# A fused convolution, gated layer and ELU layer: all TensorE products cut to 64 rows, in two streams through the lower and the upper half of the array

**Profiler page.** One profiled execution on the slowest core, in us unless ns is written; L12 is line 12 of the kernel. 1 busy time (PEld: TensorE's weight loads), 2 busy tenths in 40 slices (PEclk: granted clock), 3 DMA queues, 4 the chain that ended last, 5 costly groups with the idle time before them and its releaser, 6 DMA issues.

```text
span 1291.5 us, 16691 instructions
## 1 busy us (share of the span) xinstructions
PE 1272.9 (99%) x5440; PEld 1022.0 (79%) x5440; DVE 919.9 (71%) x1503; ACT 604.3 (47%) x1053; POOL 94.5 (7%) x84
## 2 busy tenths in 40 slices
PE   5999999999999999999999999999999999999998
PEld 4878888888888888888888888888888888888886
DVE  7887677676766767677676776767767677676776
ACT  4545445354453544545354453544535445354454
POOL 3740000000000000000000000000000000000000
PEclk9999999999999999999999999999999999999999
DMA  5210000000000000000000000000000000000000
GB/s 173 90 36 17 13 16 0 29 0 12 16 0 29 0 12 16 7 22 0 12 16 12 16 0 12 16 12 16 0 12 16 12 16 0 18 10 12 1 13 13
DMA packets 10367, 23.50 MB, mean 18 GB/s; under 512 B 1392, under 2 KB 3440, under 8 KB 10352
## 3 DMA queue, kind: packets, MB, share of 16 engines
q1 hardware_dynamic: 10208, 23.31, 5.8%
q10 hardware_dynamic: 144, 0.01, 0.0%
HBM read 17.02 MB, written 6.29 MB: 18 GB/s over the span
## 4 chain that ended last, share of the span: by engine, by line
PE 98%; DVE 1%; DMA 0%; ACT 0%; issue 0%; DVEq 0%
PE hid L209 58%; PE z_acc_a L209 13%; PE y_acc_a L209 11%; PE z_acc_b L209 9%; PE y_acc_b L209 7%; DVE mixed L476 1%; DMA cw<-conv_w 0%; DVE gw L493 0%; ACT curve L353 0%; DVE mixed L473 0%; DVE hidden L534 0%; DVE hidden L556 0%; DVE z_out L525 0%; DVE h_split L500 0%; DVE ys L485 0%
## 5 line engine op out<-in xcount | busy, mean ns | idle before, releaser
L353 ACT ACTIVATE curve<-hid 128x512 f32<-128x512 f32 x448 | 267.8, 598 | 644.5 <-PE hid L209 644.1
L209 PE MATMUL hid<-xs,gw 128*128 128x512 f32 x1800 | 449.1, 395 | 0.0
L209 PEld LDWEIGHTS hid<-xs,gw 128*128 128x128 f32 x1800 | 337.9, 188 | 82.1
L209 PE MATMUL hid<-ys,ew 128*128 128x512 f32 x1200 | 318.8, 395 | 0.0
L500 DVE TENSOR_TENSOR h_split<-hidden,h_split 128x512 fp32r<-128x512 f32 x448 | 314.6, 702 | 0.1
L534 DVE TENSOR_TENSOR hidden<-hid,curve 128x512 f32<-128x512 f32 x192 | 132.4, 690 | 205.9 <-ACT curve L353 205.9
L358 ACT CAST h_split<-hidden 128x512 fp32r<-128x512 f32 x448 | 274.3, 612 | 4.7 <-DVE hidden L556 4.7
L209 PEld LDWEIGHTS hid<-ys,ew 128*128 128x128 f32 x1200 | 225.3, 188 | 54.8
L553 DVE TENSOR_SCALAR below<-curve 128x512 f32<-128x512 f32 x256 | 114.9, 449 | 145.1 <-ACT curve L353 145.0
L209 PE MATMUL z_acc_a<-h_split,ew 128*128 128x512 f32 x720 | 206.8, 395 | 0.0
L556 DVE SCALAR_TENSOR_TENSOR hidden<-hid,below 128x512 f32<-128x512 f32 x256 | 177.1, 692 | 8.8
(11 more groups left out here) (54 smaller groups left out, 329.0 us busy)
## 6 DMA issues: line engine op xcount, KB each, us to landing
x_in<-x_windows SPq DMA_DIRECT2D x16, 518.0 KB, 3.3
raw_g<-g_weights SPq DMA_DIRECT2D x12, 352.0 KB, 3.2
out<-z_out SPq DMA_DIRECT2D x16, 256.0 KB, 2.1
raw_e<-e_weights SPq DMA_DIRECT2D x16, 224.0 KB, 2.5
out<-z_out SPq DMA_DIRECT2D x16, 128.0 KB, 2.3
x_in<-x_windows SPq DMA_DIRECT2D x2, 259.0 KB, 2.9
cw<-conv_w ACTq DMA_DIRECT2D x1, 7.0 KB, 3.0
```

The lines of the kernel that those rows point to most:

```text
L209: last = nc.tensor.matmul(acc[:], stationary, moving, start=start and n == 0, stop=stop and n == len(pairs) - 1)
L353: nc.scalar.activation(curve[:, t % 2], source[:], func).then_inc(curve_done, 1)
```

**Old kernel.**

- median of 3 runs: 1294.11 us (1293.17 to 1294.13)
- profiled execution, its own time: 1293.33 us
- its span, first to last instruction: 1291.5 us
- PE (matmul) busy: 1272.9 us, 99%
- PEld (weight load) busy: 1022.0 us, 79%
- DVE, ACT, POOL busy: 919.9, 604.3, 94.5 us

**Reference program.**

```python
x = causal_filter(x, softmax(weight))                    # (8192, 192)
y = (sigmoid(x @ w_gate) * (x @ w_val)) @ w_out          # 192 -> 1536 -> 192
h = y @ w_in                                             # 192 -> 2048
out = where(h > 0, h, exp(min(h, 0)) - 1) @ w_out2       # 2048 -> 192
```

**Patch.** Every matmul but the last twenty now has 64 contraction rows. Two streams are issued alternately: LOW (partitions 0 to 63) and UP (64 to 127). Each of their matmuls writes 128 columns into a bank of its own.

- Hidden sums: 192 rows x 3 products are 9 matmuls of 64 rows (`hid_mm`). In G, LOW makes the gate and UP the value of the same tile; in E, LOW makes the even and UP the odd tile of a pair. For this the features are kept a second time with halves exchanged (`xs` and `ys` get six parts instead of three, 4 and 5 being the exchanged ones, filled by SBUF-to-SBUF DMAs, `swap_x`, `swap_y`), and weight columns are laid out anew on the host (`halves`).
- Shares: each of the five matmuls is one of 64 rows in UP and one in LOW, into the same bank at different times (`share_mm`). In a step, LOW issues 9 hidden matmuls and then the shares, UP the shares first and then 9 hidden matmuls. New semaphores (`up_a_done`, `up_b_done`, `low_a_done`) keep the two streams apart in a bank.
- Order: step t of G holds the shares of tile t-2. Step p of E holds those of pair p-2. Steps 0 and 1 of an E phase hold one G tile's shares each (14 matmuls a stream), the other E steps two tiles' (19); of the G steps after an E phase, 0 and 1 hold two E tiles' shares each (19), the other ten one (14). `LAG` is gone.
- In G, `hi_part(t)` and `lo_part(t)` now come in tile t's own turn; in E still one tile later.
- Smaller: the opening is ordered anew (it starts at `x_hi`), weights come as 576 columns per G tile (was 704) and 768 per E pair (was 2 x 448), `take_y` of block 0 reads `z_acc`, the last four tiles' shares run as 20 full matmuls.

```diff
-                product(acc, [(hi(w, t, part), inp[:, 0]), (hi(w, t, part), inp[:, 1]),
-                              (lo(w, t, part), inp[:, 0])], True, False)
-                return product(acc, [(hi(w, t, part), inp[:, 2]), (lo(w, t, part), inp[:, 2])], False, True)
+            def hid_mm(rows, acc, w, inp, s):
+                part, kind = divmod(s, 3)
+                at = P * part + (MAIN + HALF if kind == 2 else 0)
+                features = (0, 4, 2)[part] + (1 if kind == 1 else 0)
+                return nc.tensor.matmul(acc[:], w[rows, at:at + P], inp[rows, features],
+                                        start=s == 0, stop=s == HID - 1)
...
+            def share_mm(rows, shares, k, step):
+                tiles = len(shares)
+                kind = k % 3 if k < 3 * tiles else 3 + (k - 3 * tiles) % 2
+                share = shares[k // 3 if k < 3 * tiles else (k - 3 * tiles) // 2]
...
+                if rows is UP:
+                    if kind == 0:
+                        pe.wait_ge(lo_done, share.done)
+                    if begins == "a":
+                        wait(pe, low_a_done, step - 3)
+                    if begins == "b":
+                        wait(pe, share_done, shares[0].done - 1)
...
+                else:
+                    if begins == "a":
+                        pe.wait_ge(up_a_done, step - 2)
+                    if begins == "b":
+                        pe.wait_ge(up_b_done, step - 2)
...
             def e_phase(base, step, n, prev, inp=ys, acc=z_acc):
...
+                for p in range(PAIRS):
+                    if p > 1:
+                        shares = [e_tile_share(2 * p - 4 + h, base, acc) for h in range(2)]
+                    elif prev == "G":
+                        shares = [g_tile_share(NG - 2 + p, base - NG, y_acc)]
...
+                    count = 5 * len(shares)
+                    for s in range(HID + count):
+                        if s < HID:
+                            mm = hid_mm(LOW, low, ew[:, p], inp, s)
+                            if s == HID - 1:
+                                mm.then_inc(hid_done, 1)
+                        else:
+                            share_mm(LOW, shares, s - HID, step + p)
+                        if s < count:
+                            share_mm(UP, shares, s, step + p)
+                        else:
...
+                            mm = hid_mm(UP, up, ew[:, p], inp, s - count)
+                            if s == count + HID - 1:
+                                mm.then_inc(hid_done, 1)
...
@@ scalar, e_phase
                 for t in range(NE):
                     bend(base, t, ACT.Exp, hid[t % 4])
-                    hi_part(base, t - 1)
+                    if t or prev == "E":
+                        hi_part(base, t - 1)
@@ vector, e_phase
-                    lo_part(base, t - 1)
+                    if t or prev == "E":
+                        lo_part(base, t - 1)
@@ sync
+            def swap_x(j, inp=xs):
+                sp.wait_ge(x_ready, 2 * j + 1)
+                sp.dma_start(inp[LOW, 4:6].bitcast(F32), inp[UP, 0:2].bitcast(F32)).then_inc(x_swapped, 16)
+                sp.dma_start(inp[UP, 4:6].bitcast(F32), inp[LOW, 0:2].bitcast(F32)).then_inc(x_swapped, 16)
...
             with sp.Fori(0, LOOPS) as i:
                 sp.wait_ge(tap_done, (2 * K) * (i + 3))
                 load_x(i + 3)
-                store(i)
+                swap_x(i + 2)
+                swap_y(i + 1)
+                store_a(i)
+                store_b(i)
```

More of the change, by code:

```diff
@@ L24 @@
+from collections import namedtuple
 from contextlib import ExitStack
@@ L36 @@
 T = 512
-B_ROWS = 64
-LAG = 3
+HALF = 64
+OUT = P + HALF
+MAIN = 3 * P + OUT
+LOW = slice(0, HALF)
+UP = slice(HALF, P)
+HID = 9
 RING = 4
@@ L42 @@
 BY_DVE = 2
+Share = namedtuple("Share", "acc w hi_a both_b lo_a slot done first last")
 def ffn_kernel(nc, conv_w, x_windows, g_weights, e_weights, out):
@@ L187, in _ @@
                 load_g(t)
[L188 to L192, removed]
+            swap_x(1)
+            sp.wait_ge(tap_done, 2 * (2 * K))
+            load_x(2)
+            for p in range(RAW_SLOTS, PAIRS):
+                load_e(p)
+            swap_y(0)
             with sp.Fori(0, LOOPS) as i:
@@ L205, in _ @@
         def _(pe):
[L206 to L218, removed]
@@ L234, in out_b @@
[L234 to L250, removed]
@@ new lines, in share_mm @@
+            def share_mm(rows, shares, k, step):
+                tiles = len(shares)
+                kind = k % 3 if k < 3 * tiles else 3 + (k - 3 * tiles) % 2
+                share = shares[k // 3 if k < 3 * tiles else (k - 3 * tiles) // 2]
+                at = (share.hi_a, share.hi_a, share.lo_a, share.both_b, share.both_b)[kind]
+                part = (0, 1, 0, 0, 1)[kind]
+                begins = {0: "a", 3 * tiles: "b"}.get(k)
+                ends = {3 * tiles - 1: "a", 5 * tiles - 1: "b"}.get(k)
+                if rows is UP:
[5 more added lines that the diff above has]
+                        wait(pe, share_done, shares[0].done - 1)
+                    mm = nc.tensor.matmul(share.acc[kind // 3][:], share.w[UP, at:at + P],
+                                          h_split[UP, share.slot, part],
+                                          start=share.first and kind in (0, 3), stop=False)
+                    if ends == "a":
+                        mm.then_inc(up_a_done, 1)
+                    if ends == "b":
+                        mm.then_inc(up_b_done, 1)
+                else:
[3 more added lines that the diff above has]
+                        pe.wait_ge(up_b_done, step - 2)
+                    mm = nc.tensor.matmul(share.acc[kind // 3][:], share.w[LOW, at:at + P],
+                                          h_split[LOW, share.slot, part],
+                                          start=False, stop=share.last and kind in (2, 4))
+                    if kind == 4:
+                        mm.then_inc(share_done, 1)
+                    if ends == "a":
+                        mm.then_inc(low_a_done, 1)
@@ new lines, in full_product, with both @@
+            def full_product(share, k, start, stop):
+                at = (share.hi_a, share.hi_a, share.lo_a, share.both_b, share.both_b)[k]
+                part = (0, 1, 0, 0, 1)[k]
+                return nc.tensor.matmul(share.acc[k // 3][:], share.w[:, at:at + P],
+                                        h_split[:, share.slot, part], start=start, stop=stop)
+            def opening(inp):
+                def both(t, s):
+                    gate = hid_mm(LOW, hid[2 * t], gw[:, t], inp, s)
+                    val = hid_mm(UP, hid[2 * t + 1], gw[:, t], inp, s)
+                    if s == HID - 1:
+                        gate.then_inc(hid_done, 1)
+                        val.then_inc(val_done, 1)
+                pe.wait_ge(g_hi, 1)
+                pe.wait_ge(x_hi, 1)
+                both(0, 0)
+                pe.wait_ge(x_ready, 1)
+                both(0, 1)
+                pe.wait_ge(g_hi, 2)
+                both(1, 0)
+                both(1, 1)
+                wait_g_split(pe, 0)
+                both(0, 2)
+                pe.wait_ge(x_swapped, 32)
+                both(0, 3)
+                both(0, 4)
+                both(0, 5)
+                both(1, 3)
+                both(1, 4)
@@ L278, in opening @@
                 wait_g_split(pe, 1)
-                for part, acc in enumerate(banks[1]):
-                    product(acc, [(lo(gw, 1, part), inp[:, 0])], False, False)
+                both(1, 2)
+                both(1, 5)
                 pe.wait_ge(x_ready, 2)
[L282 to L286, removed]
+                for t in range(2):
+                    for s in range(6, HID):
+                        both(t, s)
@@ L323, in _ @@
-            g_phase(0, 0, None, ys)
-            g_phase(NG, 1, "G")
-            pe.wait_ge(e_ready, 2 * NE)
+                        shares = [g_tile_share(t - 3, base, acc)] if t > 2 else []
+                    elif t > 1:
+                        shares = [g_tile_share(t - 2, base, acc)]
+                    elif prev == "G":
+                        before = [[9, 10], [11]][t]
+                        shares = [g_tile_share(h, base - NG, z_acc) for h in before]
+                    else:
+                        shares = [e_tile_share(NE - 4 + 2 * t + h, base - NE, z_acc) for h in range(2)]
@@ new lines, in g_phase @@
+                    if t == 2 and prev == "E":
+                        pe.wait_ge(y_free, 2 * n)
+                    wait(pe, hidden_done, base - 3 + 2 * t if prev == "E" and t < 2 else base + t - 1)
+                    gate, val = hid[2 * (t % 2)], hid[2 * (t % 2) + 1]
+                    count = 5 * len(shares)
+                    for s in range(HID + count):
+                        if s < HID:
+                            mm = hid_mm(LOW, gate, gw[:, t], inp, s)
+                            if s == HID - 1:
```

(25 more changed lines are left out.)

326 lines of the change are left out of this document (172 added, 154 removed).

**Outcome.** Change in run time: -3.4%.

The changed kernel takes 1249.15 us (median of 4 runs, 1248.78 to 1249.72) against 1293.71 for the kernel before in the same comparison: a ratio of 0.9656, 95% interval 0.9639 to 0.9673. The forecast was 1244, so the change saves 44.6 us where 50 were expected. The profiled execution took 1249.72 us.

What follows compares the result with a forecast made beforehand. TensorE (PE, busy 99%) was taken to bound the kernel. Sum: 21.2 opening + 5102c + 15 x (6.99 - 23c) waits + 0.5 + 6.1 + 0.8 = 133.5 + 4757c, 1244 us at c = 0.2334; own range 1220 to 1250, overall 1140 to 1345.

Steps and rivals of the forecast that it cites:

- The pace c: Time of a slot, one LOW and one UP matmul side by side: taken as 0.2334 us; own case's chance 0.45.
- Rival 1 (streaming): Each slot takes only its column stream, 0.2134 us, the other stream covering the hand-over: 1149 us; chance 0.20.
- rivals 2 and 3: Overhead shared by both streams (1339 us, chance 0.13); no overlap of the halves' matmuls or loads (1947 to 2410, 0.16).
- rival 2: Both streams pay 0.020 us per weight hand-over or issue in one place: 0.2534 us a slot, 1339 us; chance 0.13.
- One of its bounds: Weight loads in a slot: the second starts 0.11 us after the first, so two fit into 0.22 us.
- 320 slots a block: Slots (LOW and UP matmul side by side) per block fall from 340 to 320, 74.7 us less at unchanged pace.
- The new wait in the third E step: PE waits for lo_part(0), 0.66 us, then lo_part(1); 1.62 us in each of 15 E phases after G, 24.4 in all.
- Thin margins: Other waits, costed at nothing; thinnest is low_a_done at a G step's bound, 0.16 us spare.
- rival 4: Forecast pace, but 64-row results arrive later and miss thin margins: up to 16 us more, 1250 to 1262; chance 0.06.
- the exchanges by DMA: Swapped feature halves, 256 KB landing in 2.1 us; opening's has until 18 us, xs has 15 us; costed at nothing.
- step to the median: Added 0.8 us because the kernel before had a median 0.8 us above its profiled time.
- The opening: Start of the program: PE goes on at 21.2 us instead of 21.8, with 18 slots done.

Runs made afterwards that it cites:

- the table: Changed kernel plus a one-element Exp on ScalarE before the last G tile's hi_part, fetching the Exp table early: 1235.10 us, 14.1 us less.
- The two edits together: Changed kernel with tile 1's hi_part and lo_part issued earlier in E phases after G, and the Exp table fetched early: 1226.03 us, 23.1 us less.
- the early split: Changed kernel with block 1's x split at tile 8 of G(0) instead of tile 10: 1242.85 us, 6.3 us less.
- The filled opening: Changed kernel with earlier low parts, Exp table and block 1 split, plus seven unread 64-row matmul pairs during the opening's wait: 1218.40 us.
- the run with the new order: Changed kernel with hi_part(1) and lo_part(1) issued right behind tile 0's in E phases after a G phase: 1237.14 us, 12.0 us less.

**Why the prediction was right, point by point.**

**The pace c, right.** It was taken as 0.2334, that of one load and one matmul in turn, for each stream by itself. Measured: 0.2333. Rival 1 (streaming) is out, rivals 2 and 3 too. The 0.020 us of overhead exists, as rival 2 supposed, but each stream pays it beside the other. No row of the kernel before had a matmul of 64 rows, so this was a choice between values, held at 0.45, and not a derivation; 0.01 us of c would have been 48 us of the sum. One of its bounds was also read too narrowly. That a second load starts 0.11 us after the first holds for loads into the same rows (in UP at 566.48 and 566.59); in different halves they start together, so the two loads of a slot are over after 0.18 us and not after 0.30.

**320 slots a block, right.** Between 109 and 560 us (a window, columns as above) the changed kernel runs 3794 matmuls, so 640 of them, one turn, take 451 / 3794 x 640 = 76.1 us. The forecast was 76.3:

```profile
109.00:560.00 451.00, 445.46 (x3794) 354.06 (x3792) 335.08 (x548) 224.76 (x379) 18.83 (x12) 1.00 0.10 26
```

**The new wait in the third E step, right in place, cause and size:** 1.62 us forecast, 1.46 measured in 14 of the 15 phases, in the two parts that were worked out (0.66 and 0.97 forecast, about 0.49 and 0.97 measured). In the fifteenth it is 0.88. The runs confirm both causes, the table load before Exp and the order of the low parts. How much each edit brings alone was less well worked out (14.1 us for the table where 9 were expected). The two edits together give it back.

**Thin margins, right in the loop.** At the bound of a G step 0.16 us were counted as spare; PE's waits show none there, so rival 4 did not come. Outside the loop three waits for `lo_part` and one for `hidden` came that were costed at nothing, 1.6 us in all. Two are in G(1), 0.30 each. There VectorE's taps take 0.94 to 1.46 us instead of 0.74 while GpSimd still makes low parts of weights; that the one slows the other was not tested. The third is the 0.46 at 1185.90. The wait for `hidden`, about 0.5, is where tile 3 of G(0) begins:


```profile
25.09 0.47 PE L218 MATMUL hid<-ys,gw 64*128 64x512 f32 x1 [0.27 <-DVE hidden L606]
```

**Mis-sized: the exchanges by DMA.** The text took 2.1 us for a landing, from a store of that size. It said that the first "has until 18" and that those of `xs` "have 15 us". The page shows 3.6 us for either exchange:

```profile
ys<-ys SPq DMA_DIRECT2D x32, 256.0 KB, 3.6
```

Two terms follow.
- *Block 1.* The 15 us hold for the loop, where x is split in the middle of the E phase. For block 1 the split stands at tile 10 of 12 in G(0), and the exchange is issued only when G(1) starts. That costs 4.17 us of standing and 2.7 at the lower clock, 6.9; the early split brought 6.3 back, the same within the 0.9 us by which the runs of one kernel differ. One special case at the program's start was not worked out.
- *Block 0.* The exchange did land before 18, at 16.55, but 26 matmuls, thirteen slots, wait for it and last 5.09 us, most of them 0.427 us apart, since PE had stood still. PE reached tile 2 at 22.45 instead of 21.2: 1.25 us. The filled opening shows that the lower clock carries this term: there tile 2 starts at 21.14.

The account, for the profiled execution: the forecast without its step to the median is 1243.7 - 0.8 = 1242.9. The opening adds 1.25, block 1 adds 6.9, the small waits 1.6, and the E phases take 15 x 1.62 - 14 x 1.46 - 0.88 = 3.0 off. That makes 1249.65 us against 1249.72, closer than the terms are known (0.2333 for 0.2334 in 5102 slots alone is 0.5). The step itself came out the other way: the median lies 0.6 below the profiled execution, not 0.8 above. So part of the nearness of 1249.15 to 1244 is luck: 9.8 us of waits and slow slots that were costed at nothing stand against 3.0 too much in the E phases and 1.4 too much in the step to the median.

**What to carry to other kernels.**

Two matmuls of 64 rows in the two halves of the array, issued in turn, took no longer than one of 128 rows (0.233 us), so a contraction that fills four and a half passes need not be paid as five; but one queue issues both streams, and a wait of one stops both. Where a change shortens the steps of the bounding engine, work out the latency chain of every step length anew, with the table load and with the order of the engines that feed it: 0.8 us of order in each of 14 phases was worth 1% here. The first blocks of a software pipeline run in another order than its loop and need their own due times.

**What the runs showed of the hardware.**

- Two weight loads in different row halves run fully beside each other (0.18 us each, started within 0.01 us).
- The pace of a load and a matmul is the stream plus 0.020 us at the full clock: 0.233 us for 512 columns and 0.207 for 448. With loads 26 ns shorter it falls by only 1.8 ns. The Trainium skill (TensorE: Matmul & The Clock Gate, Back-to-back issue gap) gives N / 2.4 + 2.5 ns for a matmul alone and about 131 ns for pairs of load and matmul at N = 512; the runs here show neither.
- Two loads into the same half do not start together: the second comes 0.11 us after the first (566.48 and 566.59).
- After 4.17 us of standing still PE ran 6.0 us at the 1.2 GHz level; after 4.25 us in the run with the new order only seven slots were 0.427 us apart, against thirteen. In the opening the same level shows in the spacing (0.427 us), while the profile's clock column says 1.00 there.
